# Taking the first layers of two softplus tiles together in a fused attention and mixture-of-experts kernel

### Which function is being tuned?

```python
mag = np.sqrt(a_re * a_re + a_im * a_im)
scale = np.minimum(mag, 0.999) / (mag + 1e-06)
a_re_n, a_im_n = a_re * scale, a_im * scale
for t in range(S):                       # S = 768
    new_re = ar * S_re - ai * S_im
    new_im = ar * S_im + ai * S_re
    S_re, S_im = new_re + einsum('bhd,bhe->bhde', k[:, :, t], v[:, :, t]), new_im
    y[:, :, t] = einsum('bhd,bhde->bhe', q[:, :, t], S_re)

h = x @ w_in                             # 384 -> 2048
g = np.maximum(h, 0.0) + np.log1p(np.exp(-np.abs(h)))
x = g @ w_out                            # 2048 -> 384

for e in range(4):                       # 384 -> 1024 -> 384
    h = np.maximum(x @ w1[e], 0.0)
    out += p[:, e:e + 1] * (h @ w2[e])
```

### What does the change do?

In TensorE's loop over the slots, the first layers of tiles g and g + 1 are both issued at the even slot g, for all softplus tiles. The odd slot issues none. Second layers, attention stages and the expert tiles stay at their slots, and the loops of the other engines are unchanged.

```diff
             pe.wait_ge(loaded_c, 16)
             for g in range(-LEADS[0], TILES):
-                if g >= 0:
+                if 0 <= g < S_TILES and g % 2 == 0:
+                    hidden(g)
+                    hidden(g + 1)
+                elif g >= S_TILES:
                     hidden(g)
                 if SF < g < S_TILES and g % SF == LAG:
                     for p, s in stages_at(g):
```

### Where does the old version spend its time?

The page is one execution under the profiler, slowest core; times in us unless marked ns, Lnnn a source line. Parts: engine busy times, 40 slices in busy tenths (PEclk is TensorE's granted clock), DMA queues, the critical chain, the costliest instruction groups (busy, mean ns, idle before and its releaser), DMA issues.

```text
span 763.8 us, 10599 instructions
## 1 busy us (share of the span) xinstructions
PE 723.7 (95%) x4340; PEld 642.8 (84%) x4340; DVE 368.5 (48%) x549; ACT 328.8 (43%) x509; POOL 72.4 (9%) x36
## 2 busy tenths in 40 slices
PE   1389999999999999999999999999999999999995
PEld 0278999999999999999888888888888888888884
DVE  5989778887887953447413122121221212222122
ACT  7797457877787755357232112311113211111110
POOL 0000000000000000000042001430106301011010
PEclk9999999999999999999999999999999999999998
DMA  9920001111120000023060033000230000000111
GB/s 282 282 63 22 21 23 42 42 26 39 43 63 2 1 23 1 1 63 106 1 194 15 0 97 97 0 15 1 82 100 12 14 1 15 0 15 1 55 42 45
DMA packets 41259, 37.12 MB, mean 49 GB/s; under 512 B 2567, under 2 KB 39670, under 8 KB 41206
## 3 DMA queue, kind: packets, MB, share of 16 engines
q1 hardware_dynamic: 41206, 36.39, 15.6%
HBM read 33.98 MB, written 2.38 MB: 48 GB/s over the span
## 4 chain that ended last, share of the span: by engine, by line
PE 91%; ACT 4%; DVE 2%; issue 1%; DMA 1%; SPq 0%; ACTq 0%; DVEq 0%
PE h_bank L1263 12%; PE h_bank L1264 12%; PE h_bank L1265 12%; PE o_s L1314 6%; PE o_s L1323 6%; PE o_s L1317 6%; PE x_bank L1314 4%; PE x_bank L1323 4%; PE x_bank L1317 4%; PE x_bank L1161 3%; PE o_s L1275 3%; PE h_bank L1260 3%; PE x_bank L1155 2%; PE x_bank L1200 2%; PE x_bank L1208 2%; PE x_bank L1225 1%
## 5 line engine op out<-in xcount | busy, mean ns | idle before, releaser
L1094 DVE SCALAR_TENSOR_TENSOR gel<-h_bank,geh 128x512 fp32r<-128x512 f32 x96 | 66.5, 693 | 294.1 <-ACT geh L858 294.1
L858 ACT ACTIVATE geh<-h_bank 128x512 fp32r<-128x512 f32 x96 | 57.5, 599 | 301.6 <-PE x_bank L1323 157.7
L1263 PE MATMUL h_bank<-xh,wl 128*128 128x512 f32 (+1 forms) x528 | 183.6, 348 | 0.0
L1265 PE MATMUL h_bank<-xh,wh 128*128 128x512 f32 (+1 forms) x528 | 179.9, 341 | 0.0
L1264 PE MATMUL h_bank<-xl,wh 128*128 128x512 f32 (+1 forms) x528 | 179.9, 341 | 0.0
L1265 PEld LDWEIGHTS h_bank<-xh,wh 128*128 128x128 f32 x528 | 99.7, 189 | 11.3
L1263 PEld LDWEIGHTS h_bank<-xh,wl 128*128 128x128 f32 x528 | 99.9, 189 | 11.1
L1264 PEld LDWEIGHTS h_bank<-xl,wh 128*128 128x128 f32 x528 | 99.8, 189 | 11.0
L693 POOL TENSOR_TENSOR wl<-w_raw,wh 128x768 fp32r<-128x768 f32 x24 | 44.2, 1842 | 512.0 <-ACT wh L830 512.0
L834 ACT ACTIVATE sp<-sp 128x512 f32<-128x512 f32 x48 | 30.3, 632 | 51.2 <-DVE sp L1030 50.9
L1030 DVE TENSOR_SCALAR sp<-h_bank 128x512 uint32<-128x512 uint32 x48 | 33.0, 688 | 31.3 <-PE h_bank L1265 30.7
(11 more groups left out here) (208 smaller groups left out, 1162.5 us busy)
## 6 DMA issues: line engine op xcount, KB each, us to landing
w_raw<-weights SPq DMA_DIRECT2D x96, 192.0 KB, 3.7
share<-shares SPq DMA_DIRECT2D x12, 256.0 KB, 3.3
b_v<-v_rows SPq DMA_DIRECT2D x5, 384.0 KB, 3.2
b_ai<-im_rows SPq DMA_DIRECT2D x4, 384.0 KB, 3.6
b_ar<-re_rows SPq DMA_DIRECT2D x4, 384.0 KB, 3.3
b_k<-k_rows SPq DMA_DIRECT2D x4, 384.0 KB, 3.2
b_q<-q_rows SPq DMA_DIRECT2D x4, 384.0 KB, 3.9
out_t<-acc SPq DMA_DIRECT2D x8, 192.0 KB, 2.5
```

What stands on the lines that cost most here:

```text
L858: act.activation(geh[:, g % NG, :], tile_bank(g), ACT.Relu).then_inc(ge_hi, 1)
L1094: dve.scalar_tensor_tensor(gel[:, g % NG, :], tile_bank(g), 0.0, geh[:, g % NG, :].bitcast(F32), ALU.max, ALU.subtract).then_inc(ge_lo, 1)
L1263: pe.matmul(dst, w_l[:, k, :], xh[:, k, cols], start=k == 0, stop=False)
L1265: mm = pe.matmul(dst, w_h[:, k, :], xh[:, k, cols], start=False, stop=k == KC - 1)
```

### What were the times without the change?

| what | value |
|---|---|
| time, median of 3 runs | 765.74 us |
| the profiled execution's own time | 765.6 us |
| its span | 763.8 us |
| PE busy | 723.7 us (95%) |
| PE weight load (PEld) busy | 642.8 us (84%) |
| DVE (VectorE) busy | 368.5 us (48%) |
| ACT (ScalarE) busy | 328.8 us (43%) |
| POOL (GpSimd) busy | 72.4 us (9%) |
| PE's share of the chain that ended last | 91% |
| DMA, mean | 49 GB/s |

### What did the forecast say?

The prediction took TensorE as the limit where the change acts. Its terms, 1.65 + 1.2 + 1.2 - 1 = 3.05 us on 765.74, gave 768.8 us, range 766.0 to 772.5.

### Did it help?

The edit cost 0.93% of the run time.

The changed kernel takes 773.0 us, the median of four runs (771.56 to 774.26), against 765.94 us for the kernel before, measured beside it. The ratio is 1.0093, with a 95% interval of 1.0079 to 1.0107, so the change costs 6.1 to 8.2 us. The forecast was 768.8 us, with a range to 772.5. The kernel did get slower, but 773.0 us lies outside the range, and the 3.05 us forecast are less than half of what came.

A forecast was written before the change was run, and what follows sets the result against it.

The forecast's parts named there:

- the low weight halves: Tile 31, now starting at 161.15, waits for low weight halves VectorE computes from 161.86, until about 162.8: 1.65 us, once.
- TensorE as the limit, order alone changed: Where the change acts, TensorE is busy 40.00 and 39.76 us of two windows; no matmul or weight load added or removed.
- `kp`: At four group ends, transposes of the keys VectorE makes come 1.08 us later and wait some 0.3 us: 1.2 us.
- The running sum of the phases: Its second half follows one slot behind the first; estimated to lose some 1.2 us over the groups.
- The gain from idle time: TensorE's idle time in two windows and their neighbours, recovered as a pair's softplus can start earlier: about 1 us.
- The failed step: Even slot's attention delayed one first layer, 1.08 us, odd slot's at its old time; 1.2 us each for `kp` and running sum.
- The way to the other side: VectorE's queue moves forward with earlier first layers, stalls vanish, idle microsecond recovered: 764.7 us; chance of faster 0.08.

### Why the forecast had the side right and the size wrong

The change issues the first layers of two softplus tiles together at the even slot. It was forecast at 768.8 us, 3.05 us slower, with a range from 766.0 to 772.5; it took 773.0 us, outside that range and 7.1 us slower (6.1 to 8.2). In the trace of the profiled execution the change costs 6.4 us, by how much later the last expert tiles start, counted from the first tile. "Shift" below is how much later a tile's second layer starts than in the kernel before.

**The main cause** is that the even slot's attention comes one first layer later (1.08 us; 1.30 us in group 0) while the odd slot's stays, so what VectorE and ScalarE make between the two has that much less time, and TensorE waits. The second cause, worth 2.3 us, is the low weight halves of tiles 30 and 31, told below. With the pairs taken together in groups 2 to 5 only, the kernel took 768.67 us (ratio 1.0047); with the same pairs and the attention put ahead of the even slot's second layer, at its old time, it took 764.2 us (0.9988). With all pairs, and the attention at its old time from slot 18 on, it took 768.05 us (1.003) instead of 773.0. With nearly all pairs taken apart by a second layer and the attention left late it took 772.17 us (1.0092). Where nothing that the second tile needs came late (groups 2 to 5), two first layers back to back cost nothing in themselves; the lateness of what stood between them does.

**TensorE as the limit, order alone changed: held.** The busy time of VectorE and ScalarE moved by at most 0.9 us, and TensorE lost 33 matmuls in the window from 140 to 180 us.

**The low weight halves, forecast at 1.65 us once: the wait came, too small.** Tile 31 needs the low half of its weights from VectorE, and the forecast said of its coming early: "That moves nothing on VectorE". VectorE did move: the second running sum of the phases came later, VectorE's operations on it stand ahead of the weights (the first ran at 157.83 instead of 156.61 us), and the low half of tile 31's weights started at 163.09 instead of 161.86 us. Tile 31 lost 1.8 us and tile 30, which had had 0.2 us of room, another 0.4: 2.3 us by the shift of the second layers on either side. With tiles 30 and 31 taken apart, 2.1 us came back by the ratios (770.54 us, ratio 1.0066), and 2.1 us by the places of the tiles in its trace.

**`kp`, the turned keys that VectorE makes at the group ends, forecast at 1.2 us: held, about 1.5 us.** Three of the four places cost 0.25 to 0.3 us as reckoned, and the first, at 113.5 us, cost 0.7.

**The running sum of the phases, whose second half follows one slot behind the first, forecast at 1.2 us: held, about 1.0 us** (0.46, 0.29 and 0.26 us in three places). The forecast had taken it as much as `kp`, with no row of its own, so that its size came out was in part luck.

**The gain from idle time, forecast at 1 us: held, 1.2 us.** 0.48 us came at the start of group 1 and 0.77 us at the first second layer of group 5, which had waited for `xl_raw` in the kernel before.

**The failed step** is the list of what the late even-slot attention takes time from. The forecast priced `kp` and the running sum, and put all other handovers at nothing: "less even parts of groups 0 and 1 cover what the earlier softplus gives back". That left out a whole class. The waits for `kt`, the transposed keys that ScalarE copies out for the scores, come in four places and cost 0.6, 0.4, 0.6 and 0.4 us by the shift of the odd tiles, 2.0 us in all. By its own length the copy (0.57 us) looks covered by the second layer of 1.08 us that still lies ahead of its use. But an activation of 0.84 us and a cast of 0.60 us stand ahead of it on ScalarE: the copy ends 1.6 us after the second layer has begun. Two single waits were missed as well: one of 0.5 us before tile 14, whose PSUM bank VectorE had read only at 102.76 instead of about 102.0 us, and one of 0.4 us before tile 80 for `xl`, the low half of the attention's result.

The sum as measured, in us: 2.3 + 1.5 + 1.0 + 2.0 + 0.5 + 0.4 - 1.2 = 6.5, against 6.4 found in the trace and 6.1 to 8.2 in the times.

**The way to the other side**, that VectorE's queue moves forward and the stalls vanish, did not come: that queue moved back by 1.2 us at tile 31's weights. What it promised, some idle time recovered, came only when the attention kept its time: 764.2 us.

What stays open is how much of the 7.1 us between the medians is the granted clock. The profiled execution of the changed kernel, the fastest of its four, shows no fall of the clock between 60 and 760 us, so nothing of its 6.4 us is the clock. But taking all pairs together also brings a new wait of 1.0 us at 62 us, for the masked scores `am`. In three of the five profiled executions with that wait, the clock was 0.50 for 3.4 us right behind it, which cost 1.7 us each. Whether it fell in the three slower executions of the changed kernel no trace shows.

### What carries over to other kernels?

Before moving work ahead of something on the busiest engine, list every pair of steps between which it used to lie; each handover between them loses that much time, also those at which no wait shows yet. Count the room of a handover with everything that stands ahead of the operation in the other engine's queue, not by the operation's own length. Where a group of work is moved, look whether what depends on it can keep its old time: one changed condition, the attention ahead of the second layer, turned a loss of 3.5 us into a gain of about 1 us when the pairs were taken together in groups 2 to 5.

### What did the runs show of the hardware?

Short waits of TensorE were followed by a lower clock in some executions. After a wait of 1.6 us the granted clock was 0.50 (1.2 instead of 2.4 GHz) from 166.8 to 173.5 us, in the profiled execution of the kernel with all pairs, and the attention at its old time from slot 18 on; after a wait of 0.9 us it was 0.50 from 165.2 to 168.5 us, in that of the kernel which also took tiles 30 and 31 apart. After a wait of 1.0 us at 62 to 63 us it was 0.50 for 3.4 us in three more places: from 64.4 us in the first of these two kernels, from 65.1 us with only tiles 30 and 31 taken apart, and from 64.3 us with nearly all pairs taken apart and the attention late. TensorE was fully busy in all these stretches.

The mean clock over the 20 us from 160 to 180 us was 0.83 in the first case. That is 0.17 * 20 / 0.5 = 6.8 us at half clock, which costs half of that, 3.4 us: more than the wait itself. The Trainium skill ("TensorE: Matmul & The Clock Gate", Terms) reckons the penalty the same way, as the throttled time multiplied by one minus the granted share. The trace agrees for the falls at 64 to 68 us: behind each of them the first layer of tile 4 stands 1.7 us later, counted from that of tile 0, than in the changed kernel.

It does not follow every time. The changed kernel had both a wait of 1.0 us at 62 us and one of 1.6 us at 164 us, and its profiled execution kept the full clock through both. The kernel before and the two with pairs in groups 2 to 5 only had a wait of 1.4 us at 57 us and, after 60 us, none over 1.1 us; they kept the full clock as well. That these falls come from the waits is thus seen in their order in time, and was not tested by itself.
